# A strided attention, gated-MLP and Strassen feed-forward block: one hidden-state load and several weight splits are put elsewhere in the order

## The diff under test

The load of hidden quarter 3 of tile 0 is issued at the end of m = 13 instead of early in m = 12. On ScalarE the casts of rest parts 10 and 11 each come later, the latter in m = 15. On VectorE m = 14 has the rest splits 9 and 10 instead of 9, 10 and 11; of the five left, 11 and 12 come in output step 0, 13 in step 2, and 14 and 15 in step 4 (before: 12 in step 1, 13 in step 2, 14 and 15 in step 3).

```diff
 # SyncE
                     store_hidden(m, 1, 0)
-                    if m == 12:
-                        load_hidden(0, 3)
...
                     store_hidden(m, 4, 2)
-                    if m in (5, 6, 9):
-                        load_hidden(0, {5: 0, 6: 1, 9: 2}[m])
+                    if m in (5, 6, 9, 13):
+                        load_hidden(0, {5: 0, 6: 1, 9: 2, 13: 3}[m])
 # ScalarE, lockstep
                 rectify(m, P2, 0)
                 if last and q == 2:
                     rest_high(UNITS + 2 * q - 3)
-                    rest_high(UNITS + 2 * q - 2)
...
                 if q == 3:
                     form_high(following + 1)
                     form_high(following + 2)
                     form_high(following + 3)
+                if last and q == 3:
+                    rest_high(UNITS + 2 * q - 3)
...
                 rectify(m, P3, 1)
                 if last and q in (1, 2):
-                    rest_high(UNITS + 3 * q - 3)
+                    rest_high(UNITS + 2 * q - 2)
 # VectorE, lockstep
                 u3(m)
-                if last and q == 2:
-                    split_rest(dve, UNITS + 2 * q - 3)
...
+                if last and q == 2:
+                    split_rest(dve, UNITS + 2 * q - 3)
                 c12(m)
-                if last and q == 2:
-                    split_rest(dve, UNITS + 2 * q - 2)
...
                 if last and q in (1, 2):
-                    split_rest(dve, UNITS + 3 * q - 3)
+                    split_rest(dve, UNITS + 2 * q - 2)
 # VectorE, output steps
                 if s == 0:
                     for j in range(PIECES - 1):
                         form_t2(dve, B + j)
+                    split_rest(dve, UNITS + 3)
+                    split_rest(dve, UNITS + 4)
...
                 if g < FORMS * SETS:
                     prepare_step(g)
-                if s in (1, 2, 3):
-                    split_rest(dve, UNITS + 3 + s)
-                if s == 3:
+                if s == 2:
+                    split_rest(dve, UNITS + 5)
+                if s == 4:
+                    split_rest(dve, UNITS + 6)
                     split_rest(dve, UNITS + 7)
```

## What the kernel has to compute

```python
def _moe2_ref(x, g_ln, w_ch1, w_ch2):      # x (4, 576, 512), w_ch1 (512, 2048), w_ch2 (2048, 512)
    mu = np.mean(x, axis=-1, keepdims=True)
    var = np.mean((x - mu) ** 2, axis=-1, keepdims=True)
    xn = (x - mu) / np.sqrt(var + 1e-06) * g_ln
    ch = np.maximum(xn @ w_ch1, 0.0) @ w_ch2
    return (x + ch).astype(np.float32)

def reference(**kw):
    attn_out = _attn_ref(q, k, v)          # masked softmax attention, 4 local and 4 strided heads
    x = attn_out.transpose(0, 2, 1, 3).reshape(B, S, H * D)
    x = _moe_ref(x, ...)                   # GELU, layer norm, token mixing, gate, projection, residual
    return _moe2_ref(x, ...)
```

## Where the time went without the edit

| what | value |
|---|---|
| time, median of 3 runs | 666.9 us |
| profiled execution: time, span | 666.58 us, 664.8 us |
| PE busy | 655.3 us (99%) |
| DVE busy | 529.1 us (80%) |
| ACT busy | 356.8 us (54%) |
| POOL busy | 245.9 us (37%) |
| chain that ended last, PE's share | 89% |
| hardware DMA queue | 96.16 MB, 42.2% of 16 engines |
| one load of a hidden quarter (`res<-hid_scratch`) | 1152 KB, median 6.8 us to landing |

### Its profile

One profiled execution on the slowest core, in us unless ns is written; L12 is line 12 of the kernel. 1 busy time (PEld: TensorE's weight loads), 2 busy tenths in 40 slices (PEclk: granted clock), 3 DMA queues, 4 the chain that ended last, 5 costly groups with the idle time before them and its releaser, 6 DMA issues.

```text
span 664.8 us, 14064 instructions
## 1 busy us (share of the span) xinstructions
PE 655.3 (99%) x5160; PEld 622.8 (94%) x5160; DVE 529.1 (80%) x1162; ACT 356.8 (54%) x897; POOL 245.9 (37%) x258
## 2 busy tenths in 40 slices
PE   8999999999999999999999999999999999999997
PEld 4679998999899998999999999999999999999997
DVE  5967866887679868998876885786999898898883
ACT  6866864488347844434563462345684344444440
POOL 0477240635152438468436447223001412113011
PEclk9999999999999999999999999999999999999999
DMA  8660007000530051128353667869952726517301
GB/s 296 258 241 4 1 3 278 36 1 2 186 146 2 1 176 59 56 69 291 119 171 121 199 241 251 306 216 348 303 171 84 290 72 246 165 58 282 90 19 53
DMA packets 49924, 98.25 MB, mean 148 GB/s; under 512 B 4673, under 2 KB 33217, under 8 KB 47297
## 3 DMA queue, kind: packets, MB, share of 16 engines
q1 hardware_dynamic: 49152, 96.16, 42.2%
q0 software_dynamic: 704, 1.21, 0.8%
HBM read 64.83 MB, written 32.52 MB: 146 GB/s over the span
## 4 chain that ended last, share of the span: by engine, by line
PE 89%; DVE 4%; issue 2%; ACT 2%; POOL 2%; DVEq 0%; POOLq 0%; ACTq 0%
PE pair L1886 17%; PE pair L1888 17%; PE pair L1887 17%; PE pair L1677 9%; PE pair L1679 9%; PE pair L1678 9%; PE pair L1701 3%; PE pair L1734 3%; PE pair L1716 3%; ACT probs L1026 1%; DVE stage L1546 1%; PE pair L1685 1%; DVE res L1406 1%; DVE acc_a L489 1%; PE pair L1797 1%
## 5 line engine op out<-in xcount | busy, mean ns | idle before, releaser
L1886 PE MATMUL pair<-xf_hi,w_hi 128*128 128x288 f32 x896 | 265.6, 296 | 0.2
L1887 PE MATMUL pair<-xf_lo,w_hi 128*128 128x288 f32 x896 | 264.5, 295 | 0.0
L1888 PE MATMUL pair<-xf_hi,w_lo 128*128 128x288 f32 x896 | 263.6, 294 | 0.0
L1888 PEld LDWEIGHTS pair<-xf_hi,w_lo 128*128 128x128 f32 x896 | 168.8, 188 | 0.0
L1886 PEld LDWEIGHTS pair<-xf_hi,w_hi 128*128 128x128 f32 x896 | 167.9, 187 | 0.8 <-ACT rstd L1103 0.7
L1887 PEld LDWEIGHTS pair<-xf_lo,w_hi 128*128 128x128 f32 x896 | 168.2, 188 | 0.0
L1131 ACT ACTIVATE xf_hi<-res 128x576 fp32r<-128x576 f32 x140 | 94.3, 683 | 89.1 <-PE pair L1888 71.9
L1546 DVE TENSOR_TENSOR stage<-pair,stage 128x576 f32<-128x576 f32 x136 | 100.7, 752 | 39.5 <-PE pair L1888 33.3
L567 DVE TENSOR_TENSOR xf_lo<-res,xf_hi 128x576 fp32r<-128x576 f32 x140 | 109.8, 793 | 14.7 <-ACT xf_hi L1131 14.2
L1012 POOL TENSOR_TENSOR xr<-xr,stage 128x576 f32<-128x576 f32 x16 | 32.9, 2058 | 165.7 <-DVE stage L1546 165.6
L1223 ACT ACTIVATE stage<-stage 128x576 f32<-128x576 f32 x64 | 43.6, 683 | 79.8 <-DVE stage L1546 79.7
(11 more groups left out here) (134 smaller groups left out, 1285.0 us busy)
## 6 DMA issues: line engine op xcount, KB each, us to landing
hid_scratch<-stage SPq DMA_DIRECT2D x64, 288.0 KB, 3.5
res<-hid_scratch SPq DMA_DIRECT2D x16, 1152.0 KB, 6.8
w_raw<-w_ff_dram SPq DMA_DIRECT2D x16, 512.0 KB, 4.2
v_sb<-vW_dram SPq DMA_DIRECT2D x16, 384.0 KB, 6.7
xr<-x_scratch SPq DMA_DIRECT2D x16, 288.0 KB, 3.0
out_dram<-xr SPq DMA_DIRECT2D x16, 288.0 KB, 3.3
k_sb<-kT_dram SPq DMA_DIRECT2D x15, 304.0 KB, 6.3
q_sb<-qT_dram SPq DMA_DIRECT2D x15, 288.0 KB, 6.2
```

Of the source, the lines that this page charges most:

```text
L1886: pe.matmul(dst, wh, xh, start=(start and x == 0), stop=False)
L1887: pe.matmul(dst, wh, xl, start=False, stop=False)
L1888: last = pe.matmul(dst, wl, xh, start=False, stop=(stop and x == n - 1))
```

## Measured

Change in run time: +0.57%.

| | before | after |
|---|---|---|
| time, median of 6 runs each, side by side | 667.23 us (666.58 to 668.30) | 670.47 us (669.87 to 671.60) |
| ratio, with its 95% interval | | 1.0057 [1.0046, 1.0068] |
| profiled execution: time, span | 666.58 us, 664.8 us | 669.66 us, 667.9 us |
| PE, DVE, ACT, POOL busy | 655.3, 529.1, 356.8, 245.9 us | 654.9, 530.5, 356.5, 250.6 us |

A forecast was written before the change was run, and what follows sets the result against it. TensorE, busy without a gap from 459.60 to 493.20 us, was taken to set the end; no work is removed and the sum on the path is 0, giving 666.8 us, range 666.2 to 667.8 (slower: 0.09).

The forecast's parts named there:

- Only a new wait of TensorE could move the time: From 459.60 to 493.20 us TensorE is busy throughout at full clock, so there is no old wait to remove.
- The quarter is needed only by the sums at 485.96 us, over 20 us on: Hidden quarter 3, its load moved from 444.22 to near 461 us, was claimed to have over 20 us before use.
- Weights land some 3 us later, and the backlog drains: Weights queued behind the 3.5 us load land some 3 us later; the backlog drains in 482.00 to 493.20 us.
- The strongest way to slower: Last weights land 3 us past their casts, last split ends about 502 us, TensorE waits some 2.5 us: 669.4 us.
- VectorE enters 1 us earlier: VectorE enters the output stage 1 us earlier, but carries five weight splits of 1.4 us there instead of four.
- 1.2 us in hand, 0.2 us without the earlier entry: Last weight split done at 498.4 us, before step 11 reads it at 499.6 us; about 0.2 us left without earlier entry.
- over 2 us: Time that operand splits for output steps 7 to 12 were claimed to keep in hand.

## Afterwards

### Why the prediction was wrong

The forecast was 666.8 us and no change; the kernel took 670.47 us against 667.23 us, 1.0057 times as long [1.0046, 1.0068].

**The main cause** is the later place of the hidden-state load. Four sums on GpSimd wait for it (`form_t3`, which subtract quarters of the hidden state). They ran from 468.98 us on instead of 452.50 us, across VectorE's weight splits: two splits that take 1.28 us took 3.40 us. With the load put back early the kernel took 668.03 us against 667.40 us; with the load early and only the sums held back to 469.37 us it took 670.49 us, and the same two splits took 3.75 us. So the sums suffice. The load's 1.18 MB in a full DMA queue cost time too: with early sums and the same bytes loaded once more at the late place it took 670.22 us, of which the trace shows 1.6 us over the kernel with the load early, against 2.6 us for the late sums. The two do not add up, since both delay the same engine at the same time, so no share of the loss can be given to each within the changed kernel. The remaining 0.8 us (ratio 1.0012 [1.0001, 1.0023]) belongs to the moved splits and casts, since that kernel differs from the one before in nothing else.

**"Only a new wait of TensorE could move the time" was right.** TensorE was busy for all of 459.60 to 493.20 us before; after, its weight loads wait 3.6 us in four places, all for VectorE.

**"The quarter is needed only by the sums at 485.96 us, over 20 us on" was the step that failed first.** Those are VectorE's sums, and they read what GpSimd's sums leave. GpSimd's sums read the quarter first, at 452.50 us before the change, in 5.97 us. Their results are first read at 485.96 us, so the load seemed to have slack; but a transfer that lands later also moves the work that it releases. The prediction looked at GpSimd's column of 0.00 us before and did not ask what would come into it.

**"Weights land some 3 us later, and the backlog drains" was right in kind and wrong in effect.** With the load late and the casts in their old place, ScalarE's wait for one weight part grew from 2.41 to 5.58 us, 3.2 us more. In the kernel after, the casts of the rest parts in the output stage had no wait for a transfer. But earlier, casts of two first weight parts waited 0.67 us, and with the bytes alone the delay went on through ScalarE's order to the copy of P1 and to VectorE, which cost 1.6 us by the traces. The strongest way to slower in the prediction (TensorE waits 2.5 us, 669.4 us) had the late load and nearly the size, but for another reason: it had the last weights land behind their casts. That it came near is luck.

**"VectorE enters 1 us earlier" was wrong in sign.** Take as VectorE's entry the start of its combination of the second product (P2) in the last lockstep (m = 15), counted from GpSimd's last weight sum, behind which the traces can be compared. It was 26.62 us before and 29.76 us after. With the load early it was still 27.18 us. A split of 1.4 us had left m = 14, but the cast of rest part 10 now stood behind the rectification of P3 on ScalarE, and VectorE waited 1.05 us for it; and another split had moved behind two combinations, so that VectorE stood idle in its old place (0.79 us in the kernel after). With the load early and that cast ahead, the wait for it went and the entry was 26.75 us, in a trace with a wait of 1.76 us for a store ahead of it; without that wait it would have been 26.0 us by our estimate.

**"1.2 us in hand, 0.2 us without the earlier entry" was too much.** The prediction's room is the time from the last weight split to the step that reads it. With the moved splits, the five traces lose what their entry exceeds 26.04 us by (to 0.03 us), so the old entry of 26.62 us is 0.58 us too late. The sum had checked the last weight split (step 11) and operand splits to step 12, "over 2 us". With the load early and the cast put ahead, TensorE's weight loads still waited 0.3 us at step 11 and 0.3 us for the operand split of step 15, which the sum did not reach. In the kernel after, where VectorE is 3 us late, another term fails first: two weight splits stand ahead of the operand split of step 7, which ended at 494.41 us and made TensorE's longest wait, 1.6 us.

**The later cast removed a wait, but no time that could be measured.** With the load moved late and nothing else, ScalarE stood 5.58 us at a cast whose weights had not landed, with rectifications behind it, and the kernel took 671.42 us (ratio 1.0061 [1.0038, 1.0084]). With the moved casts and splits that wait is gone, and the ratio is 1.0057 [1.0046, 1.0068], the same within the noise.

What stays open: whether the last 0.8 us come from the cast's place, from the number of splits in the output stage or from their order. With the cast ahead the time was 1.0011 [0.9996, 1.0025] times that of the kernel before, which differs neither from 1.0012 nor from 1, and its trace was held up by the store. No run had the splits moved in another order.

### What to carry to other kernels

When a load is moved, list every engine that waits for it, and move their work in the timeline along with it before asking when the data is needed; work of GpSimd that lands on a full VectorE costs that engine time, where VectorE reads both inputs from SBUF, though it is another engine's. Where one engine is busy without a gap over 25 us, take its start as the one number and ask how late it may be; here, in five traces with the same order, each us of lateness past that point came out one for one at the end. An engine that "has slack at the last use" can run out of it at the first or at a later one, so every deadline behind a moved item has to be gone through.

### What the runs showed of the hardware

Four GpSimd sums of two SBUF operands of 128x576 took 5.97 us together in the kernel before, while VectorE ran only combinations with one operand in PSUM (six of them start between 453.26 and 458.05 us), and 8.20 and 8.47 us across VectorE's splits; two VectorE splits with two SBUF operands went from 1.28 or 1.29 us to 3.40 and 3.75 us in the same runs. The one split of 1280 columns in front of them, also under the sums, went only from 1.49 to 1.58 us, so which engine pays differs from one operation to the next. VectorE's combinations with one operand in PSUM kept their length: a pair of them took 1.61 us at 469.80 us under the sums in the changed kernel, and 1.61 us at 472.27 us with no sum running when the load was early. The Trainium skill, "SBUF — State Buffer", section "SBUF: two separate sides", says that GpSimd and VectorE share a port pair as a lock: of a VectorE operation with two SBUF inputs and a GpSimd operation that reads SBUF, the one that starts first holds it for its whole length, and the other blocks. The traces agree: both engines lose time, and of VectorE's operations looked at here only those with two SBUF inputs do. The kernel before had shown the price already, in two rows that the prediction had not used:

```profile
501.70 1.88 POOL L1012 TENSOR_TENSOR xr<-xr,stage 128x576 f32<-128x576 f32 x1 [43.23 <-DVE stage L1546]
```

```profile
502.32 1.88 DVE L554 TENSOR_TENSOR res<-res 128x576 f32<-128x576 f32 x1
```

VectorE's sum of this shape takes 0.76 us elsewhere; under GpSimd's operation it took 1.88 us, and ended 0.62 us after that one (504.20 against 503.58 us), as if it had waited for nearly all of it.
